# First feed-forward layer: order of the half chunks at the seam of two tiles, and ScalarE's order of products and features

## The chip, the cores and the metric

The kernel runs on one core of a Trainium2 chip. The metric is the device time of one execution in microseconds, from the median of several runs. The engines are TensorE (PE in the profile, with its weight loads as PEld), VectorE (DVE), ScalarE (ACT), GpSimd (POOL) and SyncE (SP). Each engine executes its own instructions in order and is tied to the others by semaphores only.

## The reference

Attention with a bias that depends on the distance is followed by two feed-forward layers. The change is in the first of these, with 2304 tokens, 512 features and 2048 hidden values:

```python
def _moe_ref(x, w_in, w_out):
    h = x @ w_in
    g = h * np.cos(h)
    return (g @ w_out).astype(np.float32)
```

The second layer takes its result, normalizes it over the features, and computes `silu(xn @ w_gate) * (xn @ w_val) @ w_out`. Everything is float32.

## The kernel before

The activations lie in SBUF as features by tokens, in `X`. The tokens are cut into six tiles of 384 (`NT`, `TILES_T`), the 512 features into four blocks of 128 (`KC`), and the 2048 hidden values into sixteen chunks of 128 (`C1`). A float32 product is made of three matmuls (`three_products`, L818 to L820): each operand is split into a high part, rounded to the type that TensorE reads fast, and a low part, the rest. A split takes two instructions: one engine copies the high part, and another subtracts it from the value.

In a tile, TensorE does two things for a chunk `f`. `up` (L1016) multiplies the tile's features by the chunk's columns of `w_in`: 4 blocks of 3 matmuls, into one of three PSUM banks `h_ps` (`h_at`, L981). `down` (L1023) multiplies the finished product `g` of a chunk by its rows of `w_out`: 4 times 3 matmuls, which add into four banks, one for each block of output features. `down` runs three chunks behind `up` (`LAG1` is 3). In `tile` of TensorE (L1037) each step `f` is one `down` and one `up`. In the first three steps of a tile the `down` is that of chunk 13, 14 and 15 of the tile before. This is the seam.

Between `up` and `down` a chunk passes through the other engines:

- ScalarE: `turns` (L1080), h over a full turn as an integer
- VectorE: `rough`, `fine`, `clamp` (L1116, L1121, L1126), the angle brought into range
- ScalarE: the sine (L1094)
- VectorE: `product` (L1133), `g`; it reads h from its bank a last time, and then the bank is free
- ScalarE: `high_part` (L1066), the high part of `g`, `product_high`
- GpSimd: `low_part` (L1184), the low part, `product_low`; `down` waits for it

ScalarE does `turns` of chunk f, then `high_part` of chunk f - 1, and then the sine of chunk f. The product's high and low parts have two buffers each; `high_part` waits until the `down` before the last has read its buffer.

In the last chunk of a tile the features of the next tile are split as well. VectorE and ScalarE wait until `up` of chunk 15 is done, since it reads the buffers of the old features. ScalarE makes the high parts of blocks 2 and 3 (L803, `x_high`), VectorE those of blocks 0 and 1 (L805), and VectorE all low parts (L812, `x_low`): blocks 0 and 1, then `rough` of chunk 15, and then blocks 2 and 3, `fine` and `clamp`. `up` of the new tile's chunk 0 waits for each block's `x_low` (`split`).

When `down` of chunk 15 is done, the four banks hold the tile's output. In chunk 1 of the next tile they are copied to `X` (`Norm.keep`, L865 on ScalarE for block 2, L867 on VectorE for the others): VectorE does blocks 0 and 1 behind `clamp` of chunk 1, and block 3 behind its `product`. `down` of the new tile's chunk 0 waits for each copy (`wait_kept`) before it writes the bank. It is issued in step 3 of the tile.

Behind the last tile TensorE does `down` 13, `down` 14, then two `up` of the second layer (`first_gate_and_value`), and `down` 15. In this tile ScalarE waits for the scaled features of tile 0 (`norm.scaled`) before it splits them for the second layer.

Of the kernel before, what the change touches and what calls it, by code (L numbers as in the profile page):

```python
# [41 lines left out]
LAG1, LAG2 = 3, 2  # L42
UNIT = KC * P
C1, C2 = F1 // P, F2 // P
# [770 lines left out]
def three_products(nc, out, weights, w, k, x_high, x_low, start, stop):  # L815

    high, low = weights.block(0, w, k), weights.block(1, w, k)
    nc.tensor.matmul(out, high, x_high, start=start, stop=False)  # L818
    nc.tensor.matmul(out, high, x_low, start=False, stop=False)  # L819
    return nc.tensor.matmul(out, low, x_high, start=False, stop=stop)  # L820
# [144 lines left out]
def cos_layer_phase(nc, sb, sem_of, norm, features, weights, chunks):  # L965
# [17 lines left out]
    T = TILES_T  # L983
    DOWNS = C1 - 1

    turns_ready = sem_of("m1_turns_ready")
    rough_angle = sem_of("m1_rough_angle")
    fine_angle = sem_of("m1_fine_angle")
# [5 lines left out]
    down_done = sem_of("m1_down_done")  # L994
# [11 lines left out]
    with nc.Block() as block:  # L1006

        @block.sync
        def _(sp):
            sp.dma_start(norm.rms_g[:, :], norm.ins["rms_g"]).then_inc(norm.rms_g_in, 16)  # L1010
            for w in range(HEAD + RAW, U1 + AHEAD + RAW):
                weights.load(sp, w)

        @block.tensor
        def _(pe):
            def up(t, f, first):  # L1016
                if first:
                    pe.wait_ge(weights.split, 2 * f + 1)
                if not (first and f < h_back[f]):
                    pe.wait_ge(g_ready, t * C1 + (f + 1 - h_back[f]))  # L1020
                chunks.up(pe, h_ps[h_at[f]], 2 * f, t, f == 0).then_inc(h_ready, 1)

            def down(t, f, first):  # L1023
                if first:
                    pe.wait_ge(weights.split, 2 * f + 2)
                pe.wait_ge(g_split, t * C1 + (f + 1))
                for d in range(KC):
                    if f == 0 and not first:
                        norm.wait_kept(pe, t - 1, d)
                    last = three_products(nc, norm.sums[d][:, 0:NT], weights, 2 * f + 1, d, gh[f % 2][:, :],  # L1030
                                          gl[f % 2][:, :], f == 0, f == C1 - 1)
                    if f == C1 - 1:
                        last.then_inc(x1_ready, 1)
                if f < C1 - 1:
                    last.then_inc(down_done, 1)

            def tile(t, first):  # L1037
                for f in range(C1):
                    if f >= LAG1:
                        down(t, f - LAG1, first)  # L1040
                    elif not first:
                        down(t - 1, C1 - LAG1 + f, False)
                    if not (first and f == 0):
                        up(t, f, first)
                    if not first and f == 6:
                        norm.means(pe, t - 1)
                    elif not first and f == 10:
                        norm.spread(pe, t - 1)

            tile(0, True)  # L1050
            with pe.Fori(1, T) as t:
                tile(t, False)
            for f in range(C1 - LAG1, C1 - 1):
                down(T - 1, f, False)

            chunks.first_gate_and_value(pe)
            down(T - 1, C1 - 1, False)

        @block.scalar
        def _(act):  # L1060
            def high_part(t, f, free):

                act.wait_ge(g_ready, t * C1 + (f + 1))
                if free is not None:
                    act.wait_ge(*free)
                act.activation(gh[f % 2][:, :], g[:, :], ACT.Copy).then_inc(g_high, 1)  # L1066

            def free_of(t, f, first):

                if f >= 2:  # L1070
                    return down_done, t * DOWNS + (f - 1)
                if first:
                    return None
                return (down_done, t * DOWNS) if f == 0 else (x1_ready, t * KC)

            def tile(t, first, last):
                for f in range(C1):
                    act.wait_ge(h_ready, t * C1 + (f + 1))

                    act.activation(turns[:, :], h_ps[h_at[f]][:, 0:NT], ACT.Copy, bias=0.25, scale=float(1 / (2 * np.pi))  # L1080
                                   ).then_inc(turns_ready, 1)
                    if f == C1 - 1:

                        if last:
                            act.wait_ge(norm.scaled, KC)
                        for k in ACT_PARTS:
                            features.high(act, 0 if last else t + 1, k)
                    if f > 0:
                        high_part(t, f - 1, free_of(t, f - 1, first))
                    elif not first:  # L1090
                        high_part(t - 1, C1 - 1, (down_done, t * DOWNS - 1))
                    act.wait_ge(angle_ready, t * C1 + (f + 1))

                    act.activation(angle[:, :], angle[:, :], ACT.Sin, bias=quarter[:, :]).then_inc(cos_ready, 1)  # L1094
                    if not first and f == 1:
                        for d in norm.KEPT_BY_ACT:
                            norm.keep(act, t - 1, d)

            act.wait_ge(quarter_ready, 1)
            tile(0, True, False)  # L1100
            with act.Fori(1, T - 1) as t:
                tile(t, False, False)
            tile(T - 1, False, True)
            high_part(T - 1, C1 - 1, (down_done, T * DOWNS - 1))

            act.wait_ge(chunks.gate_ready, 1)
            act.activation(chunks.silu, chunks.gate_ps[:, 0:NT], ACT.Silu).then_inc(chunks.silu_ready, 1)
# [296 lines left out]
def build(nc, ins, out_t):  # L1404
    with ExitStack() as top:
        def sb(ctx, name, shape, dtype):
            return ctx.enter_context(nc.sbuf_tensor(name, shape, dtype))

        def sem_of(name):
            return top.enter_context(nc.semaphore(name))  # L1410

        bias_scratch = nc.dram_tensor("bias_scratch", (H, S, S), F32, kind="Internal").ap()
        X = sb(top, "X", [P, KC * TOK], F32)
        weights = Weights(sb, sem_of, top, ins)
        features = Features(sb, sem_of, top, X)
        with ExitStack() as shared:
            att = Attention(nc, sb, sem_of, shared, ins, bias_scratch, X)
            bias_phase(nc, sb, sem_of, ins, bias_scratch, att)

            bank_pairs = [top.enter_context(nc.psum_tensor(f"banks{i}", [P, 2, 512], F32)) for i in range(2)]  # L1420
            banks = [top.enter_context(nc.psum_tensor(f"bank{i}", [P, 512], F32)) for i in range(KC)]
            *h_ps, rms_ps = [pair[:, i, :] for pair in bank_pairs for i in range(2)]
            chunks = Chunks(nc, sem_of, weights, features, h_ps)
            attention_phase(nc, sb, sem_of, att, features, weights, chunks, bank_pairs, banks)
        weights.add_rest(sb, top)
        chunks.add_buffers(sb, top)
        norm = Norm(nc, sb, sem_of, top, ins, X, banks, rms_ps)
        cos_layer_phase(nc, sb, sem_of, norm, features, weights, chunks)
        gated_layer_phase(nc, sb, sem_of, norm, features, weights, chunks, out_t)
# [53 lines left out]
```

## Time and profile before

| What | Value |
|---|---|
| Median of 3 runs | 1207.83 us (1207.55 to 1208.03) |
| The profiled execution | 1208.74 us |
| Its span, from the first to the last instruction | 1207.0 us |
| Mean granted TensorE clock | 0.996 |
| Busy: TensorE, VectorE, ScalarE, GpSimd | 97%, 58%, 41%, 41% |

The first feed-forward layer takes the stretch from about 341.6 to 754.5 us. Its seams are near 402, 471, 539, 607 and 675 us, and its end is behind 743 us.

A line of a timeline has the start in microseconds, the duration, the engine, the line of the kernel, the operation, the tile written and the tiles read, and in brackets how long the engine had been idle before and what ended that. Matmuls are pipelined: each of those here is shown with 0.33 us while the next starts 0.17 us after it, so starts are compared, not durations. On VectorE and ScalarE too the next instruction may start some 0.1 us before the end of the one before it.

### The profile page before, as it was taken

The page shows a single profiled execution, that of the slowest core. Times are in us where ns is not written, and L with a number is a line of the kernel's source. Part 1 is how long each engine was busy: PE and PEld are TensorE (multiplying, and loading weights), DVE is VectorE, ACT ScalarE, POOL GpSimd, SP SyncE. Part 2 cuts the span into 40 slices and gives each one's busy share as a digit, 9 for nine tenths or more (in the row PEclk, how much of TensorE's full clock was granted, in tenths as well). Part 3 has the DMA queues.
Part 4 walks back from the last instruction along what each step waited for, and adds up shares of the span by engine and source line. Part 5 has one row for each costly group of instructions (what it writes and reads, how often), then busy time and mean ns, then how long its engine had stood idle before and what let it go on. Part 6 is the DMA issues. An engine that isn't in the chain of part 4 may idle for free. (4 is left out here: it accounts for less than half of the span.)

```text
span 1207.0 us, 21829 instructions
## 1 busy us (share of the span) xinstructions
PE 1171.1 (97%) x7464; PEld 1078.6 (89%) x7464; DVE 704.4 (58%) x1540; ACT 496.3 (41%) x1034; POOL 490.4 (41%) x515
## 2 busy tenths in 40 slices
PE   5789999999989999999999999999999999999998
PEld 2267777777779999999999999999999999999998
DVE  8978888888889867777786887553011020210201
ACT  6967787787723433333343333111111111111111
POOL 3047777777766342525243362751111111111111
PEclk9989999999999999999999999999999999999999
DMA  5754535252144000000000011330000000000000
GB/s 172 247 174 126 170 99 170 100 188 81 56 114 123 18 2 1 0 0 0 0 0 0 0 36 35 105 114 27 1 1 26 0 26 0 0 26 0 26 0 26
DMA packets 46534, 69.06 MB, mean 57 GB/s; under 512 B 3712, under 2 KB 27424, under 8 KB 46496
## 3 DMA queue, kind: packets, MB, share of 16 engines
q1 hardware_dynamic: 46496, 68.60, 18.3%
q8 instruction: 19, 0.31, 0.1%
q14 instruction: 19, 0.16, 0.0%
HBM read 53.25 MB, written 15.34 MB: 57 GB/s over the span
## 5 line engine op out<-in xcount | busy, mean ns | idle before, releaser
L820 PE MATMUL banks<-x_high,w_low_rest 128*128 128x384 f32 x672 | 224.5, 334 | 0.0
L818 PE MATMUL banks<-x_high,w_high_rest 128*128 128x384 f32 x672 | 224.4, 334 | 0.0
L819 PE MATMUL banks<-x_low,w_high_rest 128*128 128x384 f32 x672 | 224.4, 334 | 0.0
L1367 DVE TENSOR_TENSOR X<-X,banks 128x384 f32<-128x384 f32 x72 | 39.8, 552 | 298.6 <-PE banks L820 298.5
L1386 POOL TENSOR_TENSOR product_low<-X,product_high 128x384 fp32r<-128x384 f32 x72 | 72.8, 1012 | 345.5 <-ACT product_high L1329 345.5
L1184 POOL TENSOR_TENSOR product_low<-g,product_high 128x384 fp32r<-128x384 f32 x96 | 102.3, 1066 | 236.9 <-ACT product_high L1066 236.9
L818 PE MATMUL bank<-product_high,w_high_rest 128*128 128x384 f32 x480 | 162.1, 338 | 0.8 <-POOL product_low L1184 0.8
L820 PE MATMUL bank<-product_high,w_low_rest 128*128 128x384 f32 x480 | 160.5, 334 | 0.0
L819 PE MATMUL bank<-product_low,w_high_rest 128*128 128x384 f32 x480 | 160.5, 334 | 0.0
L1094 ACT ACTIVATE angle<-angle,quarter 128x384 f32<-128x384 f32 x96 | 59.3, 617 | 201.9 <-DVE angle L1126 201.9
L644 DVE CUSTOM_DVE_ANT_0 probs<-banks,bias 128x576 f32<-128x576 f32 (+1 forms) x160 | 119.7, 748 | 20.6 <-PE banks L506 10.0
L594 ACT ACTIVATE probs<-probs,neg_max 128x576 f32<-128x576 f32 (+1 forms) x160 | 123.4, 771 | 9.2 <-DVE neg_max L644 7.9
L819 PEld LDWEIGHTS banks<-x_low,w_high_rest 128*128 128x128 f32 x672 | 126.1, 188 | 0.0
L818 PEld LDWEIGHTS banks<-x_high,w_high_rest 128*128 128x128 f32 x672 | 126.1, 188 | 0.0
L820 PEld LDWEIGHTS banks<-x_high,w_low_rest 128*128 128x128 f32 x672 | 126.1, 188 | 0.0
L506 PE MATMUL banks<-k_high,q_parts 128*128 128x288 f32 x320 | 108.9, 355 | 3.7 <-PEq L128 2.5
L1316 ACT ACTIVATE X<-banks 128x384 f32<-128x384 f32 x71 | 34.9, 492 | 183.4 <-PE banks L820 183.4
L1329 ACT ACTIVATE product_high<-X 128x384 fp32r<-128x384 f32 x72 | 37.8, 526 | 174.5 <-DVE X L1367 174.5
L608 ACT ACTIVATE probs_t<-bank 128x512 f32<-128x512 f32 (+1 forms) x160 | 87.2, 546 | 48.7 <-PE bank L532 48.7
L1121 DVE SCALAR_TENSOR_TENSOR angle<-turns,angle 128x384 f32<-128x384 int32 x96 | 105.4, 1098 | 3.1
L412 POOL TENSOR_SCALAR probs<-probs,inv_total 128x576 f32<-128x576 f32 (+1 forms) x80 | 59.5, 743 | 101.3 <-DVE inv_total L656 98.0
L818 PEld LDWEIGHTS bank<-product_high,w_high_rest 128*128 128x128 f32 x480 | 90.1, 188 | 2.1 <-POOL product_low L1184 1.1
(113 smaller groups left out, 2525.4 us busy)
## 6 DMA issues: line engine op xcount, KB each, us to landing
raw_qk<-in_qk SPq DMA_DIRECT2D x32, 576.0 KB, 3.8
bias_scratch<-bias_stage SPq DMA_DIRECT2D x36, 288.0 KB, 3.2
bias<-bias_scratch SPq DMA_DIRECT2D x32, 288.0 KB, 3.4
w_raw<-in_w_out SPq DMA_DIRECT2D x28, 256.0 KB, 2.7
values<-in_v SPq DMA_DIRECT2D x16, 320.0 KB, 4.1
w_raw<-in_w_in SPq DMA_DIRECT2D x16, 256.0 KB, 2.9
out_t<-X SPq DMA_DIRECT2D x5, 768.0 KB, 3.6
w_raw<-in_w_gate SPq DMA_DIRECT2D x12, 256.0 KB, 3.3
```

What stands on the lines that cost most here:

```text
L412: eng.tensor_scalar(probs[s][0:rows], probs[s][0:rows], inv_total[0:rows, s:s + 1], scalar2, ALU.mult, op1).then_inc(normed, 1)
L506: last = nc.tensor.matmul(scores[s % 2][:, half, 0:HS], att.q_parts[h][:, qt * P:(qt + 1) * P], k_part[:, half * HS:(half + 1) * HS], star ...
L594: act.activation(probs[s][0:rows], probs[s][0:rows], ACT.Exp, bias=neg_max[0:rows, s:s + 1], scale=-1.0, accum_out=total[0:rows, s:s + 1]) ...
L608: act.activation(probs_t[parity][:, h, :, qt * P:qt * P + rows], turned[s % 2][:, 0:(NQ - 1) * rows].rearrange("p (c q) -> p c q", c=NQ - ...
L644: dve.tensor_tensor_reduce(out=probs[s][0:rows], in0=scores[s % 2][0:rows, :, 0:HS], in1=bias[s][0:rows, :, :], scale=-float(D) ** -0.5, s ...
L818: nc.tensor.matmul(out, high, x_high, start=start, stop=False)
L819: nc.tensor.matmul(out, high, x_low, start=False, stop=False)
L820: return nc.tensor.matmul(out, low, x_high, start=False, stop=stop)
L1094: act.activation(angle[:, :], angle[:, :], ACT.Sin, bias=quarter[:, :]).then_inc(cos_ready, 1)
L1121: dve.scalar_tensor_tensor(angle[:, :], turns[:, :], -TWO_PI_LOW, angle[:, :], ALU.mult, ALU.add).then_inc(fine_angle, 1)
L1184: pool.tensor_tensor(gl[f % 2][:, :], g[:, :], gh[f % 2][:, :].bitcast(F32), ALU.subtract).then_inc(g_split, 1)
L1386: pool.tensor_tensor(sl[f % 2][:, :], s, sh[f % 2][:, :].bitcast(F32), ALU.subtract).then_inc(s_split, 1)
```

## The change

At the seam, TensorE does `down` 13 and `down` 14 of the old tile ahead of the new tile's `up` 0. Step 1 then has `up` 1 alone, and step 2 is `down` 15 and `up` 2, as before. The steps of the old and the new order:

```text
before: down 13, up 0, down 14, up 1, down 15, up 2, down 0, up 3
after:  down 13, down 14, up 0, up 1, down 15, up 2, down 0, up 3
```

In the last chunk of each tile, the last one too, ScalarE does `high_part` of chunk 14 ahead of the features (and ahead of its wait for `norm.scaled`), where before it did so behind them. Nothing is changed on VectorE, GpSimd and SyncE.

```diff
--- before.py
+++ after.py
@@ -983,6 +983,9 @@
     T = TILES_T
     DOWNS = C1 - 1
 
+    SEAM = ((C1 - 3, C1 - 2), (), (C1 - 1,))
+    assert len(SEAM) == LAG1
+
     turns_ready = sem_of("m1_turns_ready")
     rough_angle = sem_of("m1_rough_angle")
     fine_angle = sem_of("m1_fine_angle")
@@ -1039,7 +1042,8 @@
                     if f >= LAG1:
                         down(t, f - LAG1, first)
                     elif not first:
-                        down(t - 1, C1 - LAG1 + f, False)
+                        for late in SEAM[f]:
+                            down(t - 1, late, False)
                     if not (first and f == 0):
                         up(t, f, first)
                     if not first and f == 6:
@@ -1079,16 +1083,16 @@
 
                     act.activation(turns[:, :], h_ps[h_at[f]][:, 0:NT], ACT.Copy, bias=0.25, scale=float(1 / (2 * np.pi))
                                    ).then_inc(turns_ready, 1)
+                    if f > 0:
+                        high_part(t, f - 1, free_of(t, f - 1, first))
+                    elif not first:
+                        high_part(t - 1, C1 - 1, (down_done, t * DOWNS - 1))
                     if f == C1 - 1:
 
                         if last:
                             act.wait_ge(norm.scaled, KC)
                         for k in ACT_PARTS:
                             features.high(act, 0 if last else t + 1, k)
-                    if f > 0:
-                        high_part(t, f - 1, free_of(t, f - 1, first))
-                    elif not first:
-                        high_part(t - 1, C1 - 1, (down_done, t * DOWNS - 1))
                     act.wait_ge(angle_ready, t * C1 + (f + 1))
 
                     act.activation(angle[:, :], angle[:, :], ACT.Sin, bias=quarter[:, :]).then_inc(cos_ready, 1)
```

## Rows read from the trace of the kernel before

**Rows 1.** Engines of the whole span (page): busy us, share, instructions

```profile
PE 1171.1 (97%) x7464; PEld 1078.6 (89%) x7464; DVE 704.4 (58%) x1540; ACT 496.3 (41%) x1034; POOL 490.4 (41%) x515
```

**Rows 2.** Waits of TensorE, 400 to 760: who for whom, us, times, longest

```profile
PE banks L818 <- DVE x_low L812: 1.2, 5, 0.4
```

**Rows 3.** Timeline, TensorE, the seam at 539

```profile
538.62 0.33 PE L818 MATMUL bank<-product_high,w_high_rest 128*128 128x384 f32 x1
...
540.70 0.33 PE L818 MATMUL banks<-x_high,w_high_head 128*128 128x384 f32 x1
...
542.11 0.44 PE L818 MATMUL banks<-x_high,w_high_head 128*128 128x384 f32 x1 [0.20 <-DVE x_low L812]
...
542.39 0.34 PE L819 MATMUL banks<-x_low,w_high_head 128*128 128x384 f32 x1
...
551.58 0.33 PE L818 MATMUL bank<-product_high,w_high_head 128*128 128x384 f32 x1
```

**Rows 4.** Timeline, VectorE, around the seam at 539

```profile
535.77 1.29 DVE L1121 SCALAR_TENSOR_TENSOR angle<-turns,angle 128x384 f32<-128x384 int32 x1
...
538.15 0.56 DVE L1133 TENSOR_TENSOR g<-angle,banks 128x384 f32<-128x384 f32 x1 [0.17 <-ACT angle L1094]
...
539.47 0.55 DVE L812 TENSOR_TENSOR x_low<-X,x_high 128x384 fp32r<-128x384 f32 x1
...
540.87 1.18 DVE L812 TENSOR_TENSOR x_low<-X,x_high 128x384 fp32r<-128x384 f32 x1
...
545.32 0.56 DVE L1121 SCALAR_TENSOR_TENSOR angle<-turns,angle 128x384 f32<-128x384 int32 x1
...
545.91 1.05 DVE L1126 TENSOR_SCALAR angle<-angle 128x384 f32<-128x384 f32 x1
...
547.65 0.55 DVE L1133 TENSOR_TENSOR g<-angle,banks 128x384 f32<-128x384 f32 x1 [0.69 <-ACT angle L1094]
...
550.58 1.02 DVE L867 COPY X<-bank 128x384 f32 x2
```

**Rows 5.** Timeline, ScalarE, around the seam at 539

```profile
534.66 0.49 ACT L1080 ACTIVATE turns<-banks 128x384 int32<-128x384 f32 x1 [0.70 <-PE banks L820]
...
538.82 0.49 ACT L1080 ACTIVATE turns<-banks 128x384 int32<-128x384 f32 x1 [0.70 <-PE banks L820]
...
539.21 0.52 ACT L803 ACTIVATE x_high<-X 128x384 fp32r x1
...
540.04 0.51 ACT L1066 ACTIVATE product_high<-g 128x384 fp32r<-128x384 f32 x1
```

**Rows 6.** Timeline, GpSimd, around the seam at 539

```profile
535.64 1.01 POOL L1184 TENSOR_TENSOR product_low<-g,product_high 128x384 fp32r<-128x384 f32 x1 [3.15 <-ACT product_high L1066]
...
540.63 1.01 POOL L1184 TENSOR_TENSOR product_low<-g,product_high 128x384 fp32r<-128x384 f32 x1 [3.98 <-ACT product_high L1066]
...
545.35 1.40 POOL L1184 TENSOR_TENSOR product_low<-g,product_high 128x384 fp32r<-128x384 f32 x1 [3.71 <-ACT product_high L1066]
```

**Rows 7.** Timeline, TensorE, the first seam

```profile
405.17 0.34 PE L820 MATMUL banks<-x_high,w_low_head 128*128 128x384 f32 x1
...
405.91 0.44 PE L818 MATMUL banks<-x_high,w_high_head 128*128 128x384 f32 x1 [0.40 <-DVE x_low L812]
...
415.38 0.33 PE L818 MATMUL bank<-product_high,w_high_head 128*128 128x384 f32 x1
```

**Rows 8.** Timeline, VectorE, the first seam

```profile
402.53 0.55 DVE L1133 TENSOR_TENSOR g<-angle,banks 128x384 f32<-128x384 f32 x1 [0.69 <-ACT angle L1094]
...
403.54 0.55 DVE L812 TENSOR_TENSOR x_low<-X,x_high 128x384 fp32r<-128x384 f32 x1
```

**Rows 9.** Timeline, TensorE, behind the last tile

```profile
742.99 0.33 PE L818 MATMUL bank<-product_high,w_high_rest 128*128 128x384 f32 x1
...
746.04 0.45 PE L818 MATMUL bank<-product_high,w_high_rest 128*128 128x384 f32 x1 [0.81 <-POOL product_low L1184]
```

**Rows 10.** Timeline, GpSimd, behind the last tile

```profile
744.99 0.99 POOL L1184 TENSOR_TENSOR product_low<-g,product_high 128x384 fp32r<-128x384 f32 x1 [3.98 <-ACT product_high L1066]
```

## The prediction

> **What bounds the kernel now.** I read first the table of engines [rows 1]: TensorE is busy in 97% of the span, VectorE in 58%, ScalarE and GpSimd in 41%. An edit can therefore change the time only by changing how long TensorE stands still. I then read the waits of TensorE over the first feed-forward layer [rows 2]. Five waits on `x_low` make 1.2 us, one for each of the five seams between two tiles, and there is one more, on `product_low`, behind the last tile [rows 9]. One seam in order of time shows the rest. A half chunk, `up` or `down`, is 12 matmuls that start 0.1735 us apart: `down` of chunk 13 starts at 538.62 and the next half at 540.70, 2.08 us later [rows 3]. In `up` of the new chunk 0 the third block's first matmul starts at 542.11 and its second 0.28 us later [rows 3], where 0.17 is the rule. Six matmuls stand ahead of it in this half, so by the rule it is due at 541.74; it is 0.37 late, and with 0.11 for the slow restart the seam loses 0.48 us. I call 0.11 the restart, and count it for each stall. In the first seam the matmul ahead of it starts at 405.17 and it at 405.91 [rows 7], 0.57 late, a loss of 0.68 us. Behind the last tile `down` 14 follows `down` 13 directly; 13 starts at 742.99 and would end at 745.07, and 14 starts at 746.04 [rows 9], a loss of 0.97 + 0.11 = 1.08 us. What the seams can give is 4 x 0.48 + 0.68 = 2.6 us, and 3.7 us with the last one.
>
> Who makes `x_low` late is plain from two rows: product_low of GpSimd runs 540.63 to 541.64 [rows 6], and the subtraction of VectorE that starts at 540.87 takes 1.18 us, 0.63 longer than the one at 539.47 [rows 4]. It ends at 542.05, and TensorE goes on 0.06 later.
>
> **The change part by part.** Nothing is added or removed; every matmul, activation and transfer stays, and no DMA is moved. I count from U, the end of the old tile's last `up` (538.62 in the seam shown), and from E, the end of the new tile's first `up`.
>
> *Features off the path.* The new `up` 0 starts one half chunk later. The stall of 0.48 (0.68) goes. Late next is `down` 14, now directly behind `down` 13.
>
> *`down` 14 is wanted at U + 2.08.* It needs product_low of chunk 14. ScalarE's split is now directly behind `turns`, where an x_high stands today at 539.21, instead of at 540.04 [rows 5]; 0.83 earlier. GpSimd follows 0.59 behind it (540.04 [rows 5] to 540.63 [rows 6]), so at 539.80. There it meets VectorE's subtraction of 539.47 to 540.02 [rows 4]. What a subtraction of GpSimd does that comes while VectorE holds on is in the pair 545.32, 0.56 us [rows 4], and 545.35, 1.40 us [rows 6]: it ends 0.87 behind VectorE's end, and VectorE's next instruction (545.91, 1.05 instead of 0.36 [rows 4]) waits. So product_low ends at 540.02 + 0.87 = 540.89, and 540.81 if it isn't held. From GpSimd's end to TensorE I take 0.06 (744.99 + 0.99 [rows 10] to 746.04 [rows 9]), with 0.15 as the upper bound. `down` 14 starts at 540.95 (540.87 to 541.04), 0.25 late: a new stall of 0.36 us with the restart. So only 0.12 of the 0.48 is gained at this point. E is 540.95 + 0.11 + 2 x 2.08 = 545.22.
>
> *Features and products that this moves.* ScalarE's two x_high come 0.42 us later each; they have to be there before the third VectorE subtraction and are, at about 540.5. VectorE's second subtraction waits for GpSimd until about 541.30, which moves the rest of VectorE's sequence by about 0.8; the third isn't held any more, which gives back 0.63. product of chunk 15 ends at about 544.8, and `up` 1, which needs its bank, is wanted at 545.22: hidden, by 0.4 us. Without that cover it would cost what it is late.
>
> *`down` 15 is wanted at E + 2.08.* On ScalarE its split stands behind `turns` of the new chunk 0, which waits for the end of `up` 0. The ordinary chunk shows this chain: `turns` start 0.20 behind the end of `up` (538.62 [rows 3] to 538.82 [rows 5]), the split 0.39 later (539.21 holds that place [rows 5]), GpSimd 0.59 later, 1.01 long: E + 2.19, TensorE at E + 2.25. Today there is a `down` between `up` 0 and `up` 1 that covers it; now only `up` 1 does. A stall of 0.17 + 0.11 = 0.28.
>
> *`down` 0 of the new tile is wanted at E + 6.24, with the stall of `down` 15 at E + 6.52.* It writes the four banks that `down` 15 finishes, so it waits for `keep` (L867), which VectorE does in chunk 1 behind rough, fine and clamp. All this starts now with `up` 0 a half chunk later. The end of `up` before a `turns` is 0.20 ahead of it: 534.46 for the one at 534.66 [rows 5]. From there fine starts at +1.31 (535.77, 1.29 us long beside GpSimd's 535.64 [rows 4, 6]) and the product at +3.69 (538.15 [rows 4]). From a product to the first `keep` the seam shows 547.65 to 550.58, 2.93 us [rows 4], and a copy takes 0.55 (two take 1.02, one pitch of 0.47 and one whole). The first `keep` ends at E + 3.69 + 2.93 + 0.55 = E + 7.17. TensorE starts at E + 7.23; a stall of 0.71 and a restart. The other three copies are 0.47 apart, or on ScalarE, and the last, which stands behind product 1, ends about E + 8.6, where its bank is wanted at E + 8.9: hidden.
>
> *The seam's sum.* `down` 0 starts at 545.22 + 7.23 = 552.45 and loses 0.11 more in its restart, as if it had started at 552.56 at full pace; today it starts at 551.58 [rows 3]. That is +0.98 us (0.90 with the early GpSimd end, 1.17 with 0.15 twice). There is nothing behind it that makes it good, since TensorE is the bound. Note that the stall of `down` 15 is not added on top: the wait for `keep` is counted from E.
>
> *The first seam* has a later product: 403.12 is product 402.53 + 0.59 [rows 8], GpSimd at 403.71 during the subtraction that starts at 403.54 [rows 8] and ends at 404.09, its end 404.96, TensorE 405.02, E = 405.02 + 0.11 + 4.16 = 409.29, `down` 0 at 416.63 where today it is at 415.38 [rows 7]: +1.25.
>
> *Behind the last tile* TensorE's order is already such, and only ScalarE's part works. The split goes to 742.99 + 0.59 = 743.58, GpSimd to 744.17, its end is 745.16, TensorE starts at 745.22 instead of 746.04: -0.82 (to -0.64). The two half chunks behind it aren't held by the features, whose last subtraction ends about 747.0, before the gate's first matmul at about 747.4.
>
> *Sum:* 4 x 0.98 + 1.25 - 0.82 = +4.4 us, between 3.9 and 5.5. The profiled execution took 1208.74 us by the clock of the runs, 1.74 over its span of 1207.0; it lies 0.9 above the median of 1207.83, and I add the difference to the median: 1212.2 us.
>
> *A rule beside the rows.* The subtraction of VectorE that met GpSimd ended 0.41 behind GpSimd's end (542.05 after 541.64, [rows 4, 6]), less than its own 0.55. The Trainium skill, page "SBUF — State Buffer", section "SBUF: two separate sides", says that the port pair of the two engines is an exclusive lock held for the whole instruction, and that the other engine blocks fully. By that rule the time would be that of rival D below, 1213.7 instead of 1212.2. This case's trace agrees that one instruction holds the other off, and disagrees by about 0.15 us on how much is lost.
>
> **The rivals.**
> *A, the new waits are hidden.* Nothing late in any of the three places: -2.6 and up to -1.1 behind the last tile, -3.7 us, 1204.1. For it: these stalls are real, and the engines idle more than half of the time. Against: three chains above, each from rows, miss their time by 0.25, 0.17 and 0.7 us. It needs product_low 0.3 us sooner and `keep` 0.7 sooner.
> *B, only the chain to `keep` is shorter than I think* (VectorE catching up, as in stretches where it isn't held by GpSimd: fine 0.56 instead of 1.29 in chunk 0 alone is 0.7). Then a middle seam has 0.36 + 0.28 new for 0.48 old, +0.16; the first 0.74 + 0.11 + 0.28 for 0.68, +0.45; the last -0.82. Sum +0.3, 1208.1.
> *C, VectorE's two subtractions keep GpSimd out together.* product_low 14 then ends 0.47 later in each seam: five seams and the last, +2.8 us, 1215.0. The pair of 545.32 and 545.35 speaks against it, where VectorE's next instruction let GpSimd go first.
> *D, VectorE loses its whole duration each time it is held off*, 0.55 instead of the 0.41 of the row. fine of chunk 0 and fine of chunk 1 are both held in the chain to `keep`: 0.3 us in each of five seams, +1.5 us, 1213.7. The one row at hand speaks against it.
> *E, the features' side doesn't do what it says*: the stall on `x_low` stays. The room of `down` 14 is 2.08 us and the delay of the subtractions 0.8, so I give it no weight of its own.
>
> **How the numbers follow.** A difference of about 0.2% (2.4 us) is what a measurement of this kernel can tell from no change. My forecast, 1211.7 to 1213.3, gets 0.64; C 0.07, D 0.07, A 0.07, B and its neighbours within 0.2% 0.13; 0.02 is left above C. Slower is the forecast, C, D and the rest: 0.80; same 0.13; faster 0.07. For 8 in 10 the range takes the forecast, D, C and the neighbours between B and the forecast where `keep` is only half as late (half of 0.7 in five seams is 1.8 us less, 1210.4): 1209.6 to 1215.2.
>
> **What would show it right or wrong.** In the changed profile the waits on `x_low` should be gone from the seams. `down` 14 should wait for product_low about 0.3 us in the middle seams, 0.7 in the first, and 0.15 behind the last tile; `down` 15 about 0.2; `down` 0 of the new tile should wait 0.6 to 0.7 us for VectorE's X, which makes no wait today. If this last wait is missing, the step to `keep` was wrong, and the time is near 1208. If `down` 14 waits for 0.7 us in the middle seams, it is C. If a wait for `g` or `angle` stands ahead of `up` 1, the order on VectorE was delayed by more than I counted. Wrong altogether would be a profile in which the layer is shorter than today from its first matmul to its last.

## The result, and the profile after

| | before | changed |
|---|---|---|
| Median | 1207.97 us (6 runs, 1207.55 to 1208.88) | 1212.85 us (6 runs, 1212.11 to 1214.33) |
| Ratio, 95% interval | | 1.0039 (1.0028 to 1.0051) |
| Span of the profiled execution | 1207.0 us | 1211.1 us |

The changed kernel is 4.9 us slower, where 4.4 was forecast. The first table of the page answers to [rows 1], and the waits of TensorE from 400 to 765 us to [rows 2] (who for whom, us in total, times, longest):

```profile
PE 1172.4 (97%) x7464; PEld 1077.7 (89%) x7464; DVE 705.7 (58%) x1540; ACT 495.5 (41%) x1034; POOL 490.8 (41%) x515
```

```profile
PE bank L818 <- DVE X L867: 2.7, 5, 0.5
PE bank L818 <- POOL product_low L1188: 1.0, 2, 0.6
```

The five waits on `x_low` are gone, as the change means them to be. In their place stand five waits on VectorE's `X`, the copies of the banks at L867, with 2.7 us in total, and a second one on product_low. The view of waits shows only part of the loss: it starts to count at the modelled end of a matmul, 0.33 us behind its start. The steps from start to start show more. TensorE in the seam that answers to [rows 3], with `down` 13, 14, 15 and 0:

```profile
540.09 0.33 PE L818 MATMUL bank<-product_high,w_high_rest 128*128 128x384 f32 x1
...
542.00 0.34 PE L820 MATMUL bank<-product_high,w_low_rest 128*128 128x384 f32 x1
542.42 0.45 PE L818 MATMUL bank<-product_high,w_high_rest 128*128 128x384 f32 x1
...
548.60 0.34 PE L820 MATMUL banks<-x_high,w_low_head 128*128 128x384 f32 x1
548.94 0.45 PE L818 MATMUL bank<-product_high,w_high_rest 128*128 128x384 f32 x1
...
553.91 0.45 PE L818 MATMUL bank<-product_high,w_high_head 128*128 128x384 f32 x1 [0.51 <-DVE X L867]
554.20 0.34 PE L819 MATMUL bank<-product_low,w_high_head 128*128 128x384 f32 x1
```

A step is 0.17 us when nothing is late. `down` 14 (542.42) is 0.25 us late, `down` 15 (548.94) 0.17, and `down` 0 (553.91), whose matmul ahead started at 553.06, 0.68 late. Each has the slow second step too, 0.28, 0.28 and 0.29 us. Only the third is in the view of waits. VectorE, and GpSimd below it, in the same seam ([rows 4] and [rows 6] before):

```profile
540.94 1.84 DVE L812 TENSOR_TENSOR x_low<-X,x_high 128x384 fp32r<-128x384 f32 x2
...
545.73 0.56 DVE L1137 TENSOR_TENSOR g<-angle,banks 128x384 f32<-128x384 f32 x1 [0.68 <-ACT angle L1098]
...
548.00 1.30 DVE L1125 SCALAR_TENSOR_TENSOR angle<-turns,angle 128x384 f32<-128x384 int32 x1
...
553.31 1.01 DVE L867 COPY X<-bank 128x384 f32 x2
```

```profile
541.27 1.09 POOL L1188 TENSOR_TENSOR product_low<-g,product_high 128x384 fp32r<-128x384 f32 x1 [3.14 <-ACT product_high L1070]
547.87 1.02 POOL L1188 TENSOR_TENSOR product_low<-g,product_high 128x384 fp32r<-128x384 f32 x1 [5.51 <-ACT product_high L1070]
```

GpSimd's subtraction of chunk 14 comes at 541.27, while the first of the two subtractions that start at 540.94 is under way; it ends at 542.36, and TensorE starts 0.06 later. The one of chunk 15 ends at 548.89, and TensorE starts at 548.94. The first of the two copies starts at 553.31 and, with the 0.55 us of one copy, ends at about 553.86, and TensorE starts at 553.91.

The other two places, the first seam ([rows 7] before) and the end behind the last tile ([rows 9, 10] before), TensorE, and then GpSimd and VectorE behind the last tile:

```profile
404.25 0.44 PE L818 MATMUL bank<-product_high,w_high_rest 128*128 128x384 f32 x1 [0.58 <-POOL product_low L1188]
...
415.74 0.45 PE L818 MATMUL bank<-product_high,w_high_head 128*128 128x384 f32 x1 [0.54 <-DVE X L867]
...
747.57 0.33 PE L818 MATMUL bank<-product_high,w_high_rest 128*128 128x384 f32 x1
...
750.25 0.44 PE L818 MATMUL bank<-product_high,w_high_rest 128*128 128x384 f32 x1 [0.44 <-POOL product_low L1188]
```

```profile
748.75 1.45 POOL L1188 TENSOR_TENSOR product_low<-g,product_high 128x384 fp32r<-128x384 f32 x1 [3.14 <-ACT product_high L1070]
...
748.31 1.02 DVE L812 TENSOR_TENSOR x_low<-X,x_high 128x384 fp32r<-128x384 f32 x2
```

Where the time is, by the two traces: three times in a row the middle seams are 69.10 us apart (the steps to `down` 14 start at 472.90, 542.00, 611.10 and 680.20) and were 68.10 before (the late steps of `up` 0 start at 473.47, 541.57, 609.67 and 677.77), so each costs 1.00 us. From the start of `down` 13 to `down` 0 with its restart, the first seam takes 14.43 us (401.42 to 415.85) where it took 13.18: +1.25. Behind the last tile `down` 14 starts 2.68 us after `down` 13 where it took 3.05: -0.37. The means of the squares in the last tile (L888, six short matmuls behind `up` 6) lose 0.14 more: from the matmul ahead of them to the one behind they take 0.96 us (708.70 to 709.66) instead of 0.82 (704.25 to 705.07). GpSimd's last addition of squares ends at 708.92, and they start at 708.97. Together 4.00 + 1.25 - 0.37 + 0.14 = 5.0 us; the layer from the first seam's `down` 13 to the second layer's first matmul of its own block takes 357.90 us (401.42 to 759.32) after 352.91, 4.99 more. The spans differ by 4.1, since the stretch ahead of the seams was 0.8 us shorter in this execution (`down` 13 at 401.42 instead of 402.20), a part that the change doesn't touch.

### The profile page after: what moved, and what is told of

The parts are those of the page before. It is cut to its first block and busy times, and to the rows that moved or that the text cites. A ratio compares the mean times of both kernels' runs of the same rounds, so it can differ in the third digit from the quotient of the medians.

```text
span 1211.1 us, 21829 instructions
## 1 busy us (share of the span) xinstructions
PE 1172.4 (97%) x7464; PEld 1077.7 (89%) x7464; DVE 705.7 (58%) x1540; ACT 495.5 (41%) x1034; POOL 490.8 (41%) x515
## 5 line engine op out<-in xcount | busy, mean ns | idle before, releaser
L1125 DVE SCALAR_TENSOR_TENSOR angle<-turns,angle 128x384 f32<-128x384 int32 x96 | 108.6, 1131 | 3.1
```

The source lines that it names most:

```text
L1125: dve.scalar_tensor_tensor(angle[:, :], turns[:, :], -TWO_PI_LOW, angle[:, :], ALU.mult, ALU.add).then_inc(fine_angle, 1)
```

## The experiments

Two theories stood against each other at first. Mine: the seam is a chain, counted from U (the end of the old tile's last `up`) to E (the end of `up` 0) and from E through rough, fine, clamp, sine and the copies to `down` 0. The rival: the loss comes from the new order of the half chunks as such, or ScalarE's order has no part in it. All ratios are against runs of the kernel before on the same chip. Its median was 1207.83 us beside the first four kernels, and 1208.01 beside the other three.

### TensorE's order alone

The changed kernel with ScalarE's order put back:

```diff
                     act.activation(turns[:, :], ...).then_inc(turns_ready, 1)
-                    if f > 0:
-                        high_part(t, f - 1, free_of(t, f - 1, first))
-                    elif not first:
-                        high_part(t - 1, C1 - 1, (down_done, t * DOWNS - 1))
                     if f == C1 - 1:
...
                             features.high(act, 0 if last else t + 1, k)
+                    if f > 0:
+                        high_part(t, f - 1, free_of(t, f - 1, first))
+                    elif not first:
+                        high_part(t - 1, C1 - 1, (down_done, t * DOWNS - 1))
```

> TensorE's new order alone; ScalarE does the features ahead of the product's high part as before. My theory counts each seam from U (end of the old tile's last up) to E (end of the new up 0) and from there 7.34 us to down 0. down 14 would start 3.05 us behind the start of down 13, as it does today behind the last tile, so E = U + 3.05 + 0.11 + 4.16 = U + 7.32 and a middle seam is 14.66 us long against 12.96 before: +1.70 each, +1.7 in the first, nothing behind the last tile. Sum +8.5 us, 1216.5. The rival, that ScalarE's half matters only behind the last tile, where it gave 0.4 us, expects 1213.3.

Measured: 1216.79 us, ratio 1.0074 (1.0058 to 1.0089). The waits of TensorE, 395 to 765 us:

```profile
PE bank L818 <- POOL product_low L1188: 5.1, 6, 1.0
PE bank L818 <- DVE X L867: 2.7, 5, 0.5
```

Each of six places now waits for product_low up to 1.0 us. A tile is 69.84 us long (the matmul behind the means starts at 503.36 and at 573.20), 1.7 over the 68.10 before. The wait on X is the same 2.7 us in five places as in the changed kernel, although everything comes 0.7 us later: the chain behind E moves as a block. ScalarE's half of the change is worth 3.9 us beside the other half (1216.79 against 1212.85, not measured side by side).

### ScalarE's order alone

The kernel before with only the last hunk of the change, ScalarE's.

> ScalarE's new order alone; TensorE's order as before. My theory: GpSimd's subtraction moves from the third x_low to the second. up 0 then waits for block 1 (0.15 us) and for block 2 (0.31) with two restarts, 0.68 us against 0.48 before, +0.2 in a middle seam, +0.5 in the first, -0.4 behind the last tile: +0.9 us, 1208.9. The rival, that taking GpSimd away from the third x_low takes the stall away, expects -2.6 and -0.4, 1205.0. Seen in the waits of TensorE on x_low: more than 1.2 us for the theory, none for the rival.

Measured: 1208.70 us, ratio 1.0006 (0.9997 to 1.0015). This is within the noise of no change, so the size by time is open, but a gain of 2.6 us is excluded. The trace shows the steps. TensorE, `up` 0 in the middle seam, blocks 1 and 2:

```profile
540.98 0.34 PE L820 MATMUL banks<-x_high,w_low_head 128*128 128x384 f32 x1
541.30 0.44 PE L818 MATMUL banks<-x_high,w_high_head 128*128 128x384 f32 x1
...
541.75 0.34 PE L820 MATMUL banks<-x_high,w_low_head 128*128 128x384 f32 x1
542.23 0.44 PE L818 MATMUL banks<-x_high,w_high_head 128*128 128x384 f32 x1
```

Block 1 is 0.15 us late, block 2 0.31, and each restarts slowly; the tile is 68.28 us long (472.70 to 540.98), 0.18 over before, where 0.2 was expected. Getting GpSimd out of the way of the third `x_low` puts it in the way of the second, which takes 1.37 us (539.88) beside GpSimd's 1.09 (539.74). Behind the last tile `down` 14 starts 2.24 us after `down` 13 (743.46, 745.70) where it took 3.05 before, a gain of 0.8 where 0.4 was expected:

```profile
744.20 1.87 DVE L812 TENSOR_TENSOR x_low<-X,x_high 128x384 fp32r<-128x384 f32 x2
...
744.63 1.02 POOL L1184 TENSOR_TENSOR product_low<-g,product_high 128x384 fp32r<-128x384 f32 x1 [3.15 <-ACT product_high L1066]
```

So the layer is only 0.4 us longer by the trace (401.49 to 754.79, 353.30 after 352.91), where 0.9 was expected: that the median lies 0.9 us higher doesn't confirm the sum. What I expected to read in the view of waits was wrong: it shows 0.5 us once and not more than 1.2. It lists no step here that is late by 0.31 us or less, and those of 0.37 (before) and more.

### The copies of the banks earlier

The changed kernel, with the copies moved:

```diff
@@ ScalarE
+                    if not first and f == 1:
+                        for d in norm.KEPT_BY_ACT:
+                            norm.keep(act, t - 1, d)
                     act.wait_ge(angle_ready, t * C1 + (f + 1))
                     act.activation(angle[:, :], angle[:, :], ACT.Sin, ...)
-                    if not first and f == 1:
-                        for d in norm.KEPT_BY_ACT:
-                            norm.keep(act, t - 1, d)
@@ VectorE
-                        if f == 1:
+                        if f == 0:
                             norm.keep(dve, t - 1, 0)
                             norm.keep(dve, t - 1, 1)
+                        elif f == 1:
+                            norm.keep(dve, t - 1, 3)
...
                     product(t, f, first)
-                    if not first and f == 1:
-                        norm.keep(dve, t - 1, 3)
```

> The changed kernel with the copies of the four banks moved: VectorE does blocks 0 and 1 in chunk 0 of the new tile behind clamp, block 3 in chunk 1 behind clamp, ScalarE block 2 in chunk 1 ahead of the sine. My theory: the wait of down 0 on X (2.7 us in five seams, 0.82 each with what is behind it) goes, down 14 and down 15 still wait. Middle seam 6.60 + 6.24 + 0.28 = 13.12 us against 12.96 before, +0.16; first +0.43; last -0.37: +0.7 us, 1208.7. A rival in which down 0 is late for another reason (the order of TensorE's half chunks itself, or product_low of chunk 0) leaves it near 1212.9.

Measured: 1210.16 us, ratio 1.0015 (1.0006 to 1.0025). The wait on X is gone in all five seams, `down` 14 and 15 are as late as in the changed kernel, and the tile is 68.35 us long, +0.25 where +0.16 was expected. The difference of 0.09 is a slow second step of `down` 0, which starts in time (551.80) and goes on 0.25 us later (552.05). The changed kernel's tile was 69.10 us, so the late copies cost 0.75 us in each tile, and that cause is shown. The time is 1.5 us over what I expected. 1.0 of that is one wait that no other kernel had so far, in the last tile (waits of TensorE):

```profile
PE banks L888 <- POOL squares L881: 1.0, 1, 1.0
```

TensorE's means of squares wait once 1.0 us for GpSimd. From the matmul ahead of them to the one behind they take 1.98 us (704.96 to 706.94) instead of 0.82. With the slow steps of `down` 0 in four of the five seams, about 0.35 us, this makes up the 1.5. In the last tile of the kernel before, GpSimd's last addition of squares ended at 704.32 and TensorE's means started at 704.42: this cover was 0.1 us thick. TensorE now has no `down` 14 between `up` 0 and `down` 0 and no wait on X, so it arrives sooner behind E, and the squares don't.

### The split first as well

The kernel with early copies, and on ScalarE:

```diff
                 for f in range(C1):
+                    if f == C1 - 1:
+                        high_part(t, f - 1, free_of(t, f - 1, first))
+                    elif f == 0 and not first:
+                        high_part(t - 1, C1 - 1, (down_done, t * DOWNS - 1))
                     act.wait_ge(h_ready, t * C1 + (f + 1))
                     act.activation(turns[:, :], ...).then_inc(turns_ready, 1)
-                    if f > 0:
+                    if 0 < f < C1 - 1:
                         high_part(t, f - 1, free_of(t, f - 1, first))
-                    elif not first:
-                        high_part(t - 1, C1 - 1, (down_done, t * DOWNS - 1))
```

> As the kernel with early copies, and ScalarE does the product's high part ahead of turns in chunk 15 and in chunk 0 of a tile. My theory: product_low of chunk 14 ends 1.80 us behind U, in time for down 14, and that of chunk 15 ahead of E, in time for down 15. Middle seams 12.48 us against 12.96, -0.48 each; the first keeps a late product, +0.16; behind the last tile the whole 1.08 goes. Sum -2.8 us, 1205.1. A rival in which turns, now 0.35 us later, or VectorE's contention with GpSimd delays the features or the product of chunk 15 makes a new wait of 0.3 to 0.5 us in each seam: 1207 to 1208.

Measured: 1207.20 us, ratio 0.9996 (0.9987 to 1.0005): no change that can be told. Neither expectation is met: 2.1 us more than mine. The trace divides it. The squares wait again (0.9 us, once). The tile is 67.83 us long, 0.27 under before, where 0.48 was expected. Its seam, TensorE, has two near misses:

```profile
544.80 0.34 PE L820 MATMUL banks<-x_high,w_low_head 128*128 128x384 f32 x1
545.00 0.45 PE L818 MATMUL banks<-x_high,w_high_head 128*128 128x384 f32 x1
545.28 0.34 PE L819 MATMUL banks<-x_low,w_high_head 128*128 128x384 f32 x1
...
551.35 0.42 PE L818 MATMUL bank<-product_high,w_high_head 128*128 128x384 f32 x1
551.61 0.34 PE L819 MATMUL bank<-product_low,w_high_head 128*128 128x384 f32 x1
```

`up` 1 at 545.00 comes only 0.03 us late, and yet its second matmul starts 0.28 us behind it: the product of chunk 15 ends at 544.95 (VectorE 544.39, 0.56 us). And `down` 0 at 551.35 has the slow second step, 0.26; GpSimd's product_low of chunk 0 runs 550.19 to 551.20. It ends 0.15 us ahead of the start, and the slow step is there all the same.

### The split first, the copies left

The changed kernel with the ScalarE hunk just shown, and the copies as in the changed kernel.

> The changed kernel with the product's high part ahead of turns in chunk 15 and in chunk 0, the copies as in the changed kernel. down 14 and down 15 are no longer late in the middle seams. Theory of the chain: down 0 is still late, since it waits for a chain counted from E that begins with up 0: the copy ends 6.73 us behind E (rough 0.3 later, fine 0.73 shorter without GpSimd beside it), so down 0 waits about 0.4 us; a middle seam is 13.14 us against 12.96 before, +0.2; first +0.8; last -1.1. About +0.4 us, 1208.4. Rival, that each of the three waits has its own price and the one of down 0 stays at 0.82: middle seams 13.3 us, first -0.3 against the changed kernel: +1.3 us, 1209.3. The wait of down 0 on X in the trace tells them apart: 0.4 us late or 0.7.

Measured: 1208.53 us, ratio 1.0003 (0.9994 to 1.0013). The tile is 68.31 us long (`down` 4, behind the means: 500.38, 568.69), +0.2 as the chain has it; +0.3 was the rival's. By time the two, 1208.4 and 1209.3, can't be told apart with this interval; the wait of `down` 0 decides. The first `down` 0 behind a middle seam:

```profile
550.77 0.34 PE L820 MATMUL banks<-x_high,w_low_head 128*128 128x384 f32 x1
551.33 0.44 PE L818 MATMUL bank<-product_high,w_high_head 128*128 128x384 f32 x1 [0.23 <-DVE X L867]
```

It is 0.39 us late (0.42 in two other middle seams, 0.30 in the last of them), 0.4 for the chain and 0.7 for the rival. So removing the waits of `down` 14 and 15 also shortens the wait of `down` 0, by fine of chunk 0, which takes 0.56 us (546.16) instead of 1.30, because GpSimd isn't beside it any more (its subtraction runs from 545.23 to 546.25). `up` 1 has a slow second step here too (544.57, 544.85), which the wait behind it covers.

### rough between the two subtractions

The changed kernel, with one line moved on VectorE in the last chunk of a tile:

```diff
-                        for k in DVE_PARTS:
-                            features.low(dve, step, source, k)
+                        features.low(dve, step, source, DVE_PARTS[0])
                         rough(t, f, first)
+                        for k in DVE_PARTS[1:]:
+                            features.low(dve, step, source, k)
```

> The changed kernel, VectorE's rough of chunk 15 between its first and its second x_low. Behind the last tile product_low 14 took 1.45 us and ended 0.87 behind the end of the second x_low: GpSimd came 0.11 us after the first one had begun to end, and lost two turns. If it is only that VectorE's next subtraction was asked for at about the same moment, rough (which doesn't hold GpSimd off in any row) in between lets GpSimd go behind the first, product_low ends 0.45 earlier, and down 14 behind the last tile is 0.15 us late instead of 0.60; the middle seams stay as they are (0.25 late). If the 1.45 us have another cause, they stay.

VectorE and GpSimd behind the last tile:

```profile
748.48 0.55 DVE L812 TENSOR_TENSOR x_low<-X,x_high 128x384 fp32r<-128x384 f32 x1
748.94 0.55 DVE L1120 SCALAR_TENSOR_TENSOR angle<-turns,banks 128x384 f32<-128x384 int32 x1
...
748.91 1.02 POOL L1189 TENSOR_TENSOR product_low<-g,product_high 128x384 fp32r<-128x384 f32 x1 [3.14 <-ACT product_high L1070]
```

GpSimd's subtraction takes 1.02 us instead of 1.45, and the step to `down` 14 is 0.35 us instead of 0.77: 0.18 late where 0.15 was expected, and 0.60 in the changed kernel. The middle seams keep their 0.42. The one time of this kernel is 1212.68 us, which says nothing at this size.

The trace has what was expected, but doesn't show the cause. GpSimd comes 0.43 us behind the start of VectorE's first subtraction here (748.48, 748.91), and in the changed kernel it was 0.44 (748.31, 748.75). With ScalarE's order alone it was 0.43 as well, and GpSimd went first without rough in between. The 0.01 us may have done it, and not rough; no run tells the two apart. What the rows do show is that rough isn't held by GpSimd: it takes its usual 0.55 us beside GpSimd's 1.02.

### What the traces still showed late, moved

The kernel with early copies and the split first, plus rough between the subtractions as above, and:

```diff
@@ VectorE
                         if f == 0:
                             norm.keep(dve, t - 1, 0)
-                            norm.keep(dve, t - 1, 1)
...
-                        elif f == 7:
+                        elif f == 8:
                             norm.keep_means(dve, t - 1)
...
                     product(t, f, first)
+                    if not first and f == 0:
+                        norm.keep(dve, t - 1, 1)
@@ GpSimd
-                        elif f == 7:
+                        elif f == 8:
                             norm.power(pool, t - 1)
@@ TensorE
-                    if not first and f == 6:
+                    if not first and f == 7:
                         norm.means(pe, t - 1)
```

> The kernel with early copies and the split first, with what its trace shows late moved too: the copy of block 1 behind product 0 instead of ahead of it, rough of chunk 15 between the first two x_low, and the mean of squares one chunk later on TensorE, VectorE and GpSimd. That trace has 0.14 us for up 1 and about 0.1 for down 0 in each middle seam, and 0.95 once for the squares. If these are the causes: middle seams 12.48 us instead of 12.75, and 0.95 once, 2.0 us less than its 1207.2: 1205.1, which is 0.2% under the kernel before. If the waits only move on (squares late for the new place as well, or product_low 0 late for another reason), 1206 to 1207.

Measured: 1205.56 us (11 runs, 1205.12 to 1206.69), ratio 0.9981 (0.9972 to 0.9990): faster than the kernel before by 0.2%, and than the changed one by 0.6%. Of TensorE's waits from 395 to 765 us these are all:

```profile
PE bank L818 <- POOL product_low L1192: 0.6, 1, 0.6
PE banks L818 <- PEq L1009: 0.5, 1, 0.5
```

The first is `down` 14 in the first seam, the second the start of the second layer's block. The expected time was 1205.1. A tile takes 67.74 us (502.74 to 570.48), 0.36 under before, where 0.48 was expected. `down` 0 starts in time now, without a slow second step (549.67, 549.85), with its copy of block 1 moved. The near miss of `up` 1 stays as it was:

```profile
543.12 0.34 PE L820 MATMUL banks<-x_high,w_low_head 128*128 128x384 f32 x1
543.32 0.44 PE L818 MATMUL banks<-x_high,w_high_head 128*128 128x384 f32 x1
543.60 0.34 PE L819 MATMUL banks<-x_low,w_high_head 128*128 128x384 f32 x1
```

So rough between the subtractions gained nothing here: with the split first GpSimd comes ahead of the first subtraction (537.86 and 537.90), holds that one off (1.39 us), and is gone when the second is due, whatever stands between. Behind the last tile it comes only 0.02 us ahead (740.98, 741.00), goes second (1.45 us), and `down` 14 is 0.15 us late, which it wasn't in the kernel with both moves, where GpSimd came 0.03 ahead (744.06, 744.09) and went first (1.01 us). The squares don't wait any more, which is the move of the means.

## Why the prediction was right, point by point

- *What bounds the kernel.* Right: TensorE is busy 97% in both, and the loss is the sum of its late steps.
- *The stall on the features goes.* Right, in all five seams. Neither order alone pays: TensorE's cost 9.0 us, and ScalarE's 0.4 by the trace, which its time can't tell from nothing.
- *`down` 14, 0.25 us late with 0.11 for the restart.* Measured 0.25 and 0.11. The first of the two subtractions that held GpSimd ended at about 541.49, and GpSimd ended 0.87 behind it, as read from the pair of 545.32 and 545.35.
- *Product of chunk 15 hidden.* Right: `up` 1 makes no late step in the changed kernel. The cover was said to be 0.4 us, and with E 0.36 us sooner it is gone: the kernel with both moves is late there by 0.03.
- *`down` 15, 0.17 late.* Measured 0.17.
- *`down` 0 waits for the first copy, 0.71 us.* Measured 0.68 to 0.71; the copies moved, this wait was gone. That the wait of `down` 15 isn't added on top was right too, and not only that: its cause, GpSimd beside fine, is itself part of the chain to the copy.
- *A middle seam +0.98, the first +1.25.* Measured 1.00 and 1.25.
- *Behind the last tile -0.82.* Here a term was mis-sized: it was -0.37. The step that failed is "its end is 745.16". GpSimd came when it was forecast, 1.18 us behind the start of `down` 13 (747.57, 748.75), but I gave it 0.99 us, the time of one that isn't held, and hadn't looked at VectorE's rows at this place. It went behind VectorE's second subtraction (1.45 us, ending 0.87 behind 749.33). This is rival C, which I had for all six places or none, and it came true at one. The forecast wasn't far off as a price: with ScalarE's order alone GpSimd came 1.17 behind and took 1.02 us, and the term was -0.81.
- *The sum.* 4.4 us was forecast and 4.9 measured, and the traces give 5.0. The 0.45 behind the last tile and 0.14 at the means of the last tile make the difference. I had not looked at the means at all. Both errors go the same way, so the sum is not right by errors that cancel.
- *Rival D, the whole duration lost.* Not seen: the second subtraction in the changed kernel ends at 542.78, 0.42 behind GpSimd's end at 542.36, against a duration of 0.55. Clamp's 0.36 us without GpSimd, which the prediction gives to [rows 4], isn't in those rows; the trace has it at 543.03. *Rivals A and B* ended with the wait on X, and A also with the late `down` 14 and 15.

## What to carry to other kernels

When TensorE's order is rearranged at a seam, every half chunk that loses its neighbour loses the time in which others worked for it. List for each one what it waits for and from where that chain starts, and count the chain from the event that was moved; a chain that starts with the moved step (here the copies, behind `up` 0) is late by its whole move, minus its slack. Read such a seam in steps from start to start: the view of waits left out every step that was late by 0.31 us or less here, about a matmul's drawn length. And look for the thin covers: work that is on time by 0.1 us, as the squares were, takes back a gain as soon as one is made. In the fastest kernel here they were moved too, and didn't wait.

## What the runs showed of the hardware

- VectorE and GpSimd are tied by more than semaphores: where both work on SBUF operands one can hold the other off. Which goes first goes along with hundredths of a microsecond. In the middle seams GpSimd comes 0.33 us behind the start of VectorE's first subtraction (540.94, 541.27) and goes ahead of the second. Behind the last tile, where the second is due 0.47 behind the first, it took 1.02 us when it came 0.43 behind (with ScalarE's order alone, and with rough between), and 1.45 us, behind the second, when it came 0.44 behind (in the changed kernel, and with the copies early: 745.57, 746.01). When both start nearly together GpSimd went first with 0.03 us ahead or more (744.06, 744.09), and second with 0.01 or 0.02 ahead (744.03, 744.04, 1.44 us, with the split first alone; 740.98, 741.00, 1.45 us, in the last kernel). No run varied this time alone, and the traces count in steps of 0.01 us, so a limit isn't shown.
- Rough, which reads a PSUM bank, neither held GpSimd nor was held: 0.55 us at 748.94, while GpSimd's 1.02 us from 748.91 were under way.
- A wait that costs TensorE nothing else still has a slow step behind it: the matmul at 545.00 was 0.03 us late, and the next one came 0.28 us behind it instead of 0.17. Behind all late steps in the seams of the changed kernel the second step is 0.27 to 0.29 us. It isn't a sign of a late step alone: behind the short matmuls of the means it is 0.26 us in the kernel before too (500.71, 500.97), where no wait is shown.
